# Attention and two expert layers on one core: weight tiles loaded one per head, and another order of the beginning

## The edit

SyncE loads the weights of one tile in each of the heads 10 to 13, ahead of the copies for head n + 2, instead of four tiles behind them in head 10. In head 0, GpSimd copies the high parts (`qb`, `ka`, `qa`, 64 rows each) and five DMA copies do the rest; the low pass of the score comes ahead of the high pass, and the one-hot products go to other PSUM banks and are read in two pieces. Between the first heads' similarity products TensorE multiplies zeros, 256 columns wide, and there are other such fillers. The centroid halves are written by one product with a mask of zeros and ones. In every head ScalarE's copy of the turned one-hots moves behind the exponential. The last group of the second layer takes four products that need only the high part ahead of its wait for the low part.

```diff
 # sync
-            place_q(sp, 0)
+            sp.wait_ge(qk_lo_ready[0], 1)
+            sp.dma_start(kb[0:D, 0].bitcast(f32), qk_lo[D:P, 0].bitcast(f32)).then_inc(first_moved, 16)
+            sp.dma_start(qb[D:ROW_OH, 0].bitcast(f32), qk_lo[LOW1:D, 0].bitcast(f32)).then_inc(first_moved, 16)
...
+                if NH - 6 <= n < NH - 6 + GROUP:
+                    load_w(0, n - NH + 6, n - NH + 6)
                 if n + 2 < NH:
                     place_q(sp, n + 2)
                     place_k(sp, n + 2)
                 if n + 4 < NH:
                     load_qk(n + 4)
-                if n == NH - 6:
-                    for j in range(GROUP):
-                        load_w(0, j, j)
 # gpsimd
+            pool.wait_ge(qk_hi_ready[0], 1)
+            pool.tensor_copy(qb[0:D, 0], qk_hi[0:D, 0].bitcast(f32)).then_inc(first_written, 1)
+            pool.tensor_copy(ka[0:D, 0], qk_hi[D:P, 0].bitcast(f32)).then_inc(first_written, 1)
+            pool.tensor_copy(qa[0:D, 0], qk_hi[0:D, 0].bitcast(f32)).then_inc(first_written, 1)
+            pool.wait_ge(first_written, 3)
             v_split(0)
             qk_scale(2)
 # scalar
             split_high(0)
-            place_k_high(act, 0)
+            act.wait_ge(qk_hi_ready[0], 1)
+            act.dma_start(kb[D:K_LOW, 0].bitcast(f32), qk_hi[D + LOW1:P, 0].bitcast(f32)).then_inc(first_moved, 16)
+            act.dma_start(ka[D:ROW_OH, 0].bitcast(f32), qk_hi[D:D + LOW1, 0].bitcast(f32)).then_inc(parts_moved[0], 16)
             split_high(1)
-            place_k_low(act, 0)
+            act.wait_ge(qk_lo_ready[0], 1)
+            act.dma_start(qa[D:ROW_OH, 0].bitcast(f32), qk_lo[0:LOW1, 0].bitcast(f32)).then_inc(parts_moved[0], 16)
...
-            act.activation(qa[ROW_OH:K_OH, 0], s_ps[0][0:CLUSTERS, 0:S], ACT.Relu, scale=MASK).then_inc(q_rows_ready, 1)
+            act.activation(qa[ROW_OH:K_OH, 0, SPANS[0]], found_ps(0, 0), ACT.Relu, scale=MASK).then_inc(first_q, 1)
+            act.activation(qa[ROW_OH:K_OH, 0, SPANS[1]], found_ps(0, 1), ACT.Relu, scale=MASK).then_inc(q_rows_ready, 1)
...
-                    elif q == 2 and n + 2 < NH:
-                        exps(g + 1, extra=lambda: tops_copy(n + 2))
                     else:
                         exps(g + 1)
+                    if q == 2 and n + 2 < NH:
+                        tops_copy(n + 2)
 # vector
-            for r in range(2):
-                dve.tensor_copy(cent_f[r * D:(r + 1) * D, :, r, :],
-                                pt_ps[0][r * D:(r + 1) * D, 0:P].rearrange("p (h c) -> p h c", c=CLUSTERS)).then_inc(cent_copied, 1)
+            dve.tensor_tensor(cent_f[:, :, :, :],
+                              pt_ps[0][:, 0:P].rearrange("p (h c) -> p h c", c=CLUSTERS).unsqueeze(2).to_broadcast([P, H, 2, CLUSTERS]),
+                              halves[:, :].unsqueeze(1).unsqueeze(3).to_broadcast([P, H, 2, CLUSTERS]), ALU.mult).then_inc(cent_copied, 2)
...
+            sim_tops(1, 0)
             dve.wait_ge(oh_found, 1)
-            dve.tensor_scalar(ka[ROW_OH:K_OH, 0], s_ps[1][0:CLUSTERS, 0:S], -1.0, -1.0, ALU.add, ALU.max).then_inc(k_rows_ready, 1)
-            sim_tops(1, 0)
+            dve.tensor_scalar(ka[ROW_OH:K_OH, 0, SPANS[0]], found_ps(1, 0), -1.0, -1.0, ALU.add, ALU.max).then_inc(first_k, 1)
+            dve.tensor_scalar(ka[ROW_OH:K_OH, 0, SPANS[1]], found_ps(1, 1), -1.0, -1.0, ALU.add, ALU.max).then_inc(k_rows_ready, 1)
 # tensor
-            def similarities(n, h):
+            def similarities(n, h, between):
...
+                    if j == HALF_TILES - 1:
+                        last.then_inc(sims, 1)
+                    pe.matmul(between, warm[:, :], warm[:, :].unsqueeze(1).to_broadcast([P, 2, P]), start=True, stop=True)
...
+            def first_low(g):
+                rows = slice(g * P, (g + 1) * P)
+                for c in SPANS:
+                    pe.matmul(s_ps[g][:, c], qb[0:K_LOW, 0, rows], kb[0:K_LOW, 0, c], start=True, stop=False)
+
+            def first_high(g):
+                rows = slice(g * P, (g + 1) * P)
+                for c in SPANS:
+                    last = pe.matmul(s_ps[g][:, c], qa[0:K_OH, 0, rows], ka[0:K_OH, 0, c], start=False, stop=True)
+                last.then_inc(scores, 1)
...
                 pe.wait_ge(hid_hi_ready, t + 1)
+                if final:
+                    for o in range(2):
+                        for w in (w_out_hi, w_out_lo):
+                            pe.matmul(acc_ps[o], hid_hi[:, j % 2, o * P:(o + 1) * P], w[:, j], start=False, stop=False,
+                                      skip_group_check=True)
                 pe.wait_ge(hid_lo_ready, t + 1)
...
-            similarities(1, 1)
-            pe.wait_ge(q_rows_ready, 1)
-            pe.wait_ge(k_rows_ready, 1)
-            score(0)
+            pe.wait_ge(tops_ready, 3)
+            pe.wait_ge(first_moved, 48)
+            pe.wait_ge(first_written, 3)
+            first_low(0)
+            similarities(1, 1, s_ps[1][:, N:N + 2 * P])
+            pe.wait_ge(parts_moved[0], parts_done(0))
+            pe.wait_ge(first_k, 1)
+            pe.wait_ge(k_rows_ready, 1)
+            pe.wait_ge(first_q, 1)
+            first_high(0)
+            pe.wait_ge(q_rows_ready, 1)
             turn_tops(1)
-            score(1)
+            first_low(1)
+            first_high(1)
             find_first(1)
+            keep_busy(8, pt_ps[1])
...
                     elif n:
                         out_product(n - 1, 1, j)
+                    else:
+                        pe.wait_ge(q_rows_ready, 2)
+                        keep_busy(6)
```

More of the change, by code:

```diff
@@ L85, in build @@
         three = sb("three", [P, 1], f32)
+        halves = sb("halves", [P, 2], f32)
         cent_stat = sb("cent_stat", [P, 6], f32)
@@ L155, in build @@
         warm_ready = sem("warm_ready")
+        halves_ready = sem("halves_ready")
         cent_step = sem("cent_step")
@@ L163, in build @@
         qk_lo_ready = [sem(f"qk_lo_ready_slot{p}") for p in range(2)]
+        first_written = sem("first_written")
+        first_moved = sem("first_moved")
+        first_q = sem("first_q")
+        first_k = sem("first_k")
         parts_moved = [sem(f"parts_moved_slot{p}") for p in range(2)]
@@ L216, in build @@
         PART_DMAS = 10
-        FIRST_DMAS = 8
+        FIRST_DMAS = 2
         PAIRS = NH // 2
-        N_CONSTS = 13
+        N_CONSTS = 12
         TILES = NH * NT
         def sim_ps(n, h):
-            return pt_ps[0][:, h * SIMS:(h + 1) * SIMS] if n == 1 else s_ps[h][:, S:S + SIMS]
+            return s_ps[h][:, 0:SIMS] if n == 1 else s_ps[h][:, S:S + SIMS]
         def sim_third(k):
@@ L232, in turned_ps, with found_ps @@
             return o_ps[0:OH, 0:2 * P] if n < 2 else s_ps[1][0:OH, S:S + 2 * P]
+        def found_ps(r, c):
+            return ((pt_ps[2], o_ps), (pt_ps[1], pt_ps[0]))[r][c][0:CLUSTERS, 0:SPANS[c].stop - SPANS[c].start]
         def blocks(tile, u):
@@ L470, in qk_high @@
                 pool.wait_ge(parts_moved[n % 2], parts_done(n - 2))
+                if n == 2:
+                    pool.wait_ge(first_moved, 48)
                 pool.tensor_copy(qk_hi[:, n % 2], qk_raw[:, n % 2]).then_inc(qk_hi_ready[n % 2], 1)
@@ L518, in _ @@
             pool.wait_ge(consts, 5)
-            pool.memset(cent_f[:, :, :, :], 0.0).then_inc(consts, 1)
+            pool.memset(halves[0:D, 1:2], 0.0).then_inc(halves_ready, 1)
+            pool.memset(halves[D:P, 0:1], 0.0).then_inc(halves_ready, 1)
+            pool.memset(halves[0:D, 0:1], 1.0).then_inc(halves_ready, 1)
+            pool.memset(halves[D:P, 1:2], 1.0).then_inc(halves_ready, 1)
+            pool.wait_ge(halves_ready, 4)
+            pool.memset(three[:, :], 3.0).then_inc(consts, 1)
             pool.tensor_copy(ident_bf[:, :], ident[:, :]).then_inc(consts, 1)
@@ L529, in _ @@
             pool.memset(one[:, :], 1.0).then_inc(consts, 1)
-            pool.memset(three[:, :], 3.0).then_inc(consts, 1)
-            pool.wait_ge(consts, 12)
+            pool.wait_ge(consts, 11)
             pool.tensor_copy(first_bf[:, :], first[:, :, :].rearrange("p j c -> p (j c)")).then_inc(consts, 1)
             pool.wait_ge(consts, N_CONSTS)
+            pool.wait_ge(qk_hi_ready[0], 1)
[3 more added lines that the diff above has]
+            pool.wait_ge(first_written, 3)
             v_split(0)
@@ L733, in _ @@
             dve.wait_ge(cent_step, 6)
-            for r in range(2):
-                dve.tensor_scalar(cent_n[:, r], cent[:, :], cent_stat[:, 2:3], None, ALU.mult).then_inc(cent_step, 1)
+            dve.tensor_scalar(cent_n[:, :, :], cent[:, :].unsqueeze(1).to_broadcast([P, 2, D]), cent_stat[:, 2:3], None,
+                              ALU.mult).then_inc(cent_step, 2)
             def split_low(n):
@@ L745, in sim_tops @@
                 best = sim_max[:, h * NT:(h + 1) * NT]
-                dve.wait_ge(sims, 2 * n + (2 if n == 1 else h + 1))
+                dve.wait_ge(sims, 2 * n + h + 1)
```

(39 more changed lines are left out.)

## The computation

```python
q_assign = np.argmax(np.einsum('bhsd,hcd->bhsc', q_n, c_n), axis=-1)
k_assign = np.argmax(np.einsum('bhsd,hcd->bhsc', k_n, c_n), axis=-1)
mask = q_assign[:, :, :, None] == k_assign[:, :, None, :]
scores = scale * np.matmul(q, k.transpose(0, 1, 3, 2))
scores = np.where(mask, scores, -1000000000.0)
attn = softmax(scores); x = attn @ v
# first layer:  g = relu(h) + log1p(exp(-|h|)), h = x @ w_in;  x = g @ w_out
# second layer: g = h * clip(h + 3, 0, 6) / 6,  h = x @ w_in;  y = g @ w_out
```

## Where the time went without the edit

| | before |
|---|---|
| median of 3 runs | 779.09 us (776.96 to 781.44) |
| the profiled execution | 779.18 us, span 777.4 us |
| mean granted clock of TensorE | 0.991 |
| TensorE busy | 767.1 us (99%) |
| VectorE busy | 458.9 us (59%) |
| GpSimd busy | 396.9 us (51%) |
| ScalarE busy | 333.0 us (43%) |
| DMA | 93.25 MB, mean 120 GB/s |

### Its profile

The page is one execution under the profiler, slowest core; times in us unless marked ns, Lnnn a source line. Parts: engine busy times, 40 slices in busy tenths (PEclk is TensorE's granted clock), DMA queues, the critical chain, the costliest instruction groups (busy, mean ns, idle before and its releaser), DMA issues.

```text
span 777.4 us, 12564 instructions
## 1 busy us (share of the span) xinstructions
PE 767.1 (99%) x3950; PEld 652.9 (84%) x3950; DVE 458.9 (59%) x822; ACT 333.0 (43%) x621; POOL 396.9 (51%) x324
## 2 busy tenths in 40 slices
PE   8999999998999999999999999999999999999998
PEld 7899999998988878888888888888888888888886
DVE  5889989987986564454444644464444453444443
ACT  4788788886886433443333443331111211121112
POOL 5448657657765364444445354454444545444451
PEclk8999999999999999999999999999999999999999
DMA  8478677678651523232332223233232432324211
GB/s 223 112 175 190 145 186 187 151 181 254 151 136 24 163 82 109 83 107 85 105 97 92 106 83 108 85 106 109 81 108 89 155 105 84 108 83 162 87 48 55
DMA packets 52907, 93.25 MB, mean 120 GB/s; under 512 B 9632, under 2 KB 16000, under 8 KB 52864
## 3 DMA queue, kind: packets, MB, share of 16 engines
q1 hardware_dynamic: 52608, 92.12, 41.5%
q10 hardware_dynamic: 256, 0.59, 0.3%
HBM read 64.42 MB, written 4.67 MB: 89 GB/s over the span
## 4 chain that ended last, share of the span: by engine, by line
PE 75%; SPq 1%; issue 1%; DMA 1%; ACT 1%; DVE 0%; POOL 0%; ACTq 0%; POOLq 0%
PE pt_ps L1003 25%; PE s_ps L984 11%; PE s_ps L985 11%; PE s_ps L986 11%; PE o_ps L1003 8%; PE o_ps L971 3%; PE pt_ps L951 3%; PE s_ps L937 1%; PE s_ps L939 1%; DMA oh_dram<-oh_rows 1%; PE s_ps L907 0%; SPq L321 0%; ACT probs L606 0%; DMA ka<-oh_dram 0%; SPq L320 0%
## 5 line engine op out<-in xcount | busy, mean ns | idle before, releaser
L557 POOL TENSOR_TENSOR w_in_lo<-w_in_raw,w_in_hi 128x512 fp32r<-128x512 f32 x92 | 118.7, 1291 | 278.1 <-DVE w_out_hi L801 278.1
L984 PE MATMUL s_ps<-x_hi,w_in_hi 128*128 128x512 f32 (+1 forms) x384 | 149.8, 390 | 0.8 <-POOL w_out_lo L558 0.5
L985 PE MATMUL s_ps<-x_lo,w_in_hi 128*128 128x512 f32 (+1 forms) x384 | 149.4, 389 | 0.0
L986 PE MATMUL s_ps<-x_hi,w_in_lo 128*128 128x512 f32 (+1 forms) x384 | 149.4, 389 | 0.0
L671 ACT ACTIVATE act_b<-s_ps,three 128x512 f32<-128x512 f32 x48 | 33.1, 690 | 214.4 <-PE s_ps L986 214.4
L558 POOL TENSOR_TENSOR w_out_lo<-w_out_raw,w_out_hi 128x512 fp32r<-128x512 f32 x92 | 119.0, 1293 | 0.0
L854 DVE SCALAR_TENSOR_TENSOR hid_f<-act_b,s_ps 128x512 f32<-128x512 f32 x48 | 33.1, 689 | 134.0 <-ACT act_b L671 134.0
L785 DVE TENSOR_TENSOR p_lo<-pt_ps,p_hi 128x512 fp32r<-128x512 f32 x144 | 98.3, 686 | 22.3 <-ACT p_hi L615 19.1
L852 DVE SCALAR_TENSOR_TENSOR hid_f<-s_ps,act_b 128x512 f32<-128x512 f32 x48 | 33.2, 692 | 126.8 <-ACT act_b L666 126.8
L615 ACT ACTIVATE p_hi<-pt_ps 128x512 fp32r<-128x512 f32 x144 | 85.8, 597 | 35.9 <-PE pt_ps L951 35.9
L779 DVE TENSOR_REDUCE neg_max<-s_ps 128x1 f32<-128x768 f32 x96 | 91.2, 950 | 7.6 <-PE s_ps L939 6.2
(11 more groups left out here) (127 smaller groups left out, 1386.0 us busy)
## 6 DMA issues: line engine op xcount, KB each, us to landing
w_in_raw<-in_w_in SPq DMA_DIRECT2D x96, 256.0 KB, 2.6
w_out_raw<-in_w_out SPq DMA_DIRECT2D x96, 256.0 KB, 2.8
qk_raw<-in_qk SPq DMA_DIRECT2D x16, 384.0 KB, 3.6
v_raw<-in_v SPq DMA_DIRECT2D x16, 192.0 KB, 3.9
qa<-qk_hi SPq DMA_DIRECT2D x16, 192.0 KB, 3.3
qb<-qk_hi SPq DMA_DIRECT2D x16, 192.0 KB, 3.5
inv_all<-inv_dram SPq DMA_DIRECT2D x16, 192.0 KB, 3.6
o_low<-o_sb SPq DMA_DIRECT2D x16, 192.0 KB, 2.9
```

The source lines that it names most:

```text
L557: pool.tensor_tensor(w_in_lo[:, s], w_in_raw[:, s], w_in_hi[:, s].bitcast(f32), ALU.subtract).then_inc(wl_ready, 1)
L984: pe.matmul(h_ps[j], w_in_hi[:, j, d], hi, start=d == 0, stop=False)
L985: pe.matmul(h_ps[j], w_in_hi[:, j, d], lo, start=False, stop=False)
L986: last = pe.matmul(h_ps[j], w_in_lo[:, j, d], hi, start=False, stop=d == DT - 1)
```

## Expected

TensorE was taken to bound the kernel nearly everywhere, 767.1 us busy of 777.4. The terms 2.9 + 3.7 + 0.4 = 7.0 us off 779.1 gave 772.1, stated as 772.3 us, range 768.8 to 776.3.

## Timing with the edit

The changed kernel took 772.0 us as a median of 5 runs (771.3 to 772.44), against 779.09 us before (five runs, 776.96 to 781.44); the ratio is 0.99, with a 95% interval of 0.9884 to 0.9916.

A forecast was written before the change was run, and what follows sets the result against it.

The forecast's parts named there:

- the third term: End of the kernel: four products needing only the high part fill the 0.46 us before the last group, worth 0.4 us.
- the other two: The gains forecast at the beginning, 2.9 us, and at the burst of eight weight transfers in the eleventh head, 3.7 us.
- The weights: Eleventh head: without the burst of eight weight transfers, the 2.01 us wait and 1.7 us at half clock all come back.
- The beginning: First head: halved copy bytes, low passes first and zero products give 2.9 us; 1.4 with the clock lost again.
- an earlier first score: First head: high passes end near 12.8 us instead of about 14.2, worth 1.4 us.
- The clock's share: About 13 to 22.3 us: full clock holds for most of the stretch, worth 1.5 us, since softmax then paces the tiles.
- The end: Last group: four products needing only the high part fill the 0.46 us before it, worth 0.4 us.
- The rest: Centroid copy saves 0.2 us, wider similarities give it back; ScalarE's copy behind the exponential, where TensorE is full: 0.
- The rival: Spread weight loads delay copies in four heads, 11.1 us more, less 3.3 elsewhere: 786.9 us; slower given 0.03.

## Review

### Why the prediction was right, and where one of its terms was not

The forecast was 772.3 us, with 768.8 to 776.3 as the range, and 772.0 us was measured. The main cause is that TensorE, which is busy for 99% of the span, no longer waits and no longer runs at half clock at two places: 3.2 us were won in the first 28 us, and 3.8 us where the first weights are loaded, together 7.0 of the 7.1 us by which the span fell. That the forecast sum, 7.0 us, meets the 7.1 us so closely is in part luck: the third term, 0.4 us, was wrong, and the other two came out 0.3 and 0.1 us above their forecasts and made up for it.

**The weights, forecast 3.7 us, measured 3.8 to 3.9 us.** The forecast took the wait of 2.01 us and half of a stretch of about 3.4 us at half clock. With the burst alone put back the kernel took 775.87 us instead of 772.0; the wait was there again with 1.6 us and the half clock after it. What the forecast had said only vaguely, that the one-hot write behind the burst "lands late", the timelines make exact: nearly all of the delay is SyncE's queue. Before the change eight issues took from 176.72 to 181.39 us, while the rows to be written had been ready since 177.40. The write, which in the head before went out at once, went out 4.1 us late, and from there to the first read took 4.84 us, against 4.64 in the head before. Spread out, one tile holds the queue for 1.1 us.

**The beginning, forecast 2.9 us, measured 3.2 us.** It was split into 1.4 us for an earlier first score and 1.5 us for the clock. The first score did end 1.46 us earlier, at 12.73 us, but that is not the shorter path alone: its high pass starts only 0.42 us earlier, and part of the rest is that it runs at full clock. The clock's share is borne out by two runs from both sides: without any of the added fillers (the zero products that TensorE multiplies to stay busy) the changed kernel took 773.96 us, 1.96 us more, and the fillers alone, added to the kernel before, took 777.48 us, 1.45 us less than that kernel in the same round. What is left for the shorter path is a difference, 1.2 to 1.7 us; no run took that path back alone. The two shares are not known better than that, as the second of these differences is no larger than its interval. That the softmax and no longer TensorE paces these tiles, as the forecast had it, fits the run without the fillers of the first head's tiles: TensorE waited up to 0.89 us for an exponential there, and the median did not rise clearly.

Which filler does it was not forecast, and the forecast named no cause for the fall of the clock but the wait for the first score's copies. Without the zero products between the similarities the wait was gone, with 0.17 us of idleness in its place, and the clock still fell at the first score. The median was 773.62 us, with runs from 771.58 to 777.35, and the mean clock was 0.993 or less in three of the ten. Without the fillers of the first head's tiles it took 772.18 us, as good as unchanged, and the mean clock was 0.998 or more in all four runs, as it was 1.00 in all five of the changed kernel. Of the two kinds it is thus the products between the similarities that hold the clock. Their worth in time is less sure: 1.4 us by these two medians, whose intervals (ratios 0.9911 to 0.9949 and 0.9887 to 0.9922) still overlap.

**The end, forecast 0.4 us, measured 0.** This step failed: it took TensorE's last product for what the end of the kernel hangs on. The forecast said that the four products that need only the high part fill the 0.46 us before the last group, and are worth 0.4 us. They do fill it, and ScalarE's last copy starts 7.50 us earlier where the span ends only 7.1 us earlier. But behind TensorE stand four stores of 256 KB, and with the old order the time from the last copy to the end is 3.0 us, with the new one 3.4. The early products finish the first output after five products instead of three, so the first store starts no sooner after the work before it (its copy starts 1.56 us after the group before began its last product, against 1.43), while the other three follow more closely. With the old order put back the kernel took 771.88 us, the same. What ends last there is the run of stores and not TensorE: from the issue of the first store to the end it is 4.5 us before and 4.4 after. While the four stores run after the change, the trace shows 397 to 418 GB/s in each half microsecond from 767.0 to 769.0 us. The Trainium skill, in "DMA: Bandwidth & Descriptors", section "Where 436 GB/s comes from", puts the ceiling of the fabric at 435 GB/s, and says that between HBM and SBUF the HBM side binds at about 358. The trace agrees with the first and lies above the second.

**The rest, forecast 0.** The copy moved behind the exponential, in each of the first 14 heads, moved next to nothing: the lead of the changed kernel is 3.17 us at the product for head 2 and 3.31 us at that for head 12. The single copy of the centroids brought the first similarity from 6.08 to 5.94 us, and the products behind the similarities of head 0 start at 8.25 us in both traces, so that was given back as forecast. No run took either of the two back alone. The rival, in which the spread loads delay the copies of four heads by 3.7 us each, did not come: the waits of TensorE in the heads sum to less than 1 us, and none is for the one-hot rows.

### What to carry to other kernels

On a kernel that one engine fills, look for the few places where it waits and count the half clock behind the wait as well: here a wait of 2.0 us cost 3.8. Closing a wait is not always enough to keep the clock; here zero products between the narrow ones were needed as well. A burst of DMA issues holds its queue, here for 4.7 us with eight of them (0.43 to 0.46 us for seven, 1.30 us for one), so put no more of them ahead of a short-lead transfer than that transfer can spare. Before you hurry the last products of a kernel, look whether the first store comes sooner by it, since otherwise the stores take it back.

### What the runs showed of the hardware

- TensorE does not start at full speed, and when it gets there differs from one execution to the next. The first 34 products of 128 columns took 3.81 us in seven traces (0.11 us each), and 3.41 us in that of the changed kernel, although that work is the same in all eight; full speed, told by the length of equal products, came at about 4 us there, near 6 us in the kernel before, near 10.5 us in the kernel before with fillers, and near 20 us in the changed kernel without fillers. The Trainium skill says in "TensorE: Matmul & The Clock Gate", section "What's actually happening", that "the default state is throttled, and activity releases the throttle", and that the point of the change varies by about 500 ns. The traces agree with the first, with the numbers above; the point itself is spread far wider here, from about 4 to near 20 us, though not all of these kernels do the same work past the first 6 us.
- Ahead of its first change the granted clock is shown as 1.00, even where every product has double length (twelve passes in 2.77 us instead of 1.53). The mean clock of a run misses that time too: the slowest run without fillers, 775.97 us, has the highest mean of its kernel, 1.00 against 0.993. At the beginning of a trace the lengths of equal products are the better clock. And a mean slightly below 1 can come from the idle end of a run: in the trace without the fillers of the first head's tiles the clock reads 1.00 up to 769 us, when TensorE has done its last product, and 0.71 from there on, which makes the mean 0.999.
- A wait and a fall of the clock don't always go together. In the kernel before the clock fell at about 12.4 us, 0.8 us into the wait of 0.95 us, and again at about 189.9 us, 1.2 us after the wait of 2.01 us had ended. Without the zero products between the similarities it fell at about 12.0 us, behind 0.17 us of idleness. Without the fillers of the first head's tiles it stayed at 1.00 through waits of 0.89 and 0.98 us, in stretches in which TensorE was busy for 0.88 and 1.28 us of 2. So neither the length of a wait nor the share of busy time alone tells where the clock falls.
